# A fourth on-chip place for the attention tiles of a retention, soft-MoE and bilinear kernel

**Trace summary.** One profiled execution on the slowest core, in us unless ns is written; L12 is line 12 of the kernel. 1 busy time (PEld: TensorE's weight loads), 2 busy tenths in 40 slices (PEclk: granted clock), 3 DMA queues, 4 the chain that ended last, 5 costly groups with the idle time before them and its releaser, 6 DMA issues.

```text
span 413.4 us, 10207 instructions
## 1 busy us (share of the span) xinstructions
PE 378.1 (91%) x4215; PEld 273.2 (66%) x4215; DVE 170.9 (41%) x276; ACT 125.4 (30%) x246; POOL 168.7 (41%) x157
## 2 busy tenths in 40 slices
PE   1899989887989898999999999699799999989896
PEld 1778677766777677464545444478588888778775
DVE  1455465355535454350031001699733225432450
ACT  1022312221322133322343212322624434423342
POOL 1242322123232321754445420399744536754470
PEclk9999999999999999999999999789999999999999
DMA  8998999799989989778599990422214444434432
GB/s 264 341 319 275 369 363 363 233 364 355 351 266 380 394 310 356 296 281 331 208 400 421 419 380 5 86 71 96 96 45 150 176 175 176 160 116 175 177 120 101
DMA packets 38088, 102.93 MB, mean 249 GB/s; under 512 B 3552, under 2 KB 7968, under 8 KB 34208
## 3 DMA queue, kind: packets, MB, share of 16 engines
q1 hardware_dynamic: 38048, 102.34, 67.2%
HBM read 92.00 MB, written 10.32 MB: 248 GB/s over the span
## 4 chain that ended last, share of the span: by engine, by line
PE 69%; DMA 14%; SPq 5%; issue 4%; POOL 3%; DVE 3%; ACT 1%; ACTq 0%; DVEq 0%; POOLq 0%
PE psum L950 14%; PE psum L761 12%; PE psum L776 7%; PE psum L654 7%; DMA pkg_sb<-in_tiles 7%; DMA c_sb<-c_rows 7%; PE psum L620 6%; PE psum L681 5%; PE psum L918 4%; PE psum L640 3%; PE psum L667 3%; PE psum L716 3%; PE psum L692 2%; POOL feat L586 2%; SPq L502 2%
## 5 line engine op out<-in xcount | busy, mean ns | idle before, releaser
L586 POOL TENSOR_TENSOR feat<-c_sb 128x512 f32<-128x512 f32 x45 | 62.6, 1415 | 45.6 <-DMA c_sb<-c_rows 29.6
L542 POOL TENSOR_TENSOR pkg_sb<-pkg_sb,const_sb 128x512 f32<-128x512 f32 x36 | 37.6, 1044 | 105.7 <-DMA pkg_sb<-in_tiles 105.7
L1135 DVE TENSOR_TENSOR weights_t<-psum,const_sb 128x512 f32<-128x512 f32 x72 | 46.3, 685 | 41.1 <-PE psum L620 33.6
L950 PE MATMUL psum<-m_hi,feat_hi 128*128 128x512 f32 x144 | 56.5, 393 | 5.1 <-ACT out_sb L1117 3.5
L950 PE MATMUL psum<-m_hi,feat_lo 128*128 128x512 f32 x144 | 56.1, 390 | 0.0
L950 PE MATMUL psum<-m_lo,feat_hi 128*128 128x512 f32 x144 | 56.0, 389 | 0.0
L394 DVE TENSOR_TENSOR feat_lo<-feat,feat_hi 128x512 fp32r<-128x512 f32 x32 | 28.4, 887 | 60.3 <-ACT feat_hi L1085 58.4
L620 PE MATMUL psum<-pkg_sb 64*64 64x64 f32 (+1 forms) x1152 | 36.1, 259 | 17.2 <-DMA pkg_sb<-in_tiles 15.4
L620 PEld LDWEIGHTS psum<-pkg_sb 64*64 64x64 f32 x1152 | 29.4, 137 | 24.3 <-DMA pkg_sb<-in_tiles 17.2
L1085 ACT CAST feat_hi<-feat 128x512 fp32r<-128x512 f32 x45 | 27.7, 623 | 55.7 <-POOL feat L586 55.7
L654 PE MATMUL psum<-weights_t,pkg_sb 128*64 128x128 f32 x576 | 40.8, 283 | 1.8 <-issue 1.8
(11 more groups left out here) (126 smaller groups left out, 551.5 us busy)
## 6 DMA issues: line engine op xcount, KB each, us to landing
pkg_sb<-in_tiles SPq DMA_DIRECT2D x76, 256.0 KB, 5.5
pkg_sb<-in_tiles SPq DMA_DIRECT2D x32, 512.0 KB, 5.8
unit_a<-in_units SPq DMA_DIRECT2D x11, 1024.0 KB, 7.5
unit_x<-in_units SPq DMA_DIRECT2D x9, 1024.0 KB, 6.9
c_sb<-c_rows SPq DMA_DIRECT2D x36, 256.0 KB
out<-out_sb SPq DMA_DIRECT2D x36, 256.0 KB, 7.0
fold_raw<-in_fold SPq DMA_DIRECT2D x12, 512.0 KB, 7.4
unit_a<-in_units SPq DMA_DIRECT2D x12, 512.0 KB, 6.6
```

The costliest lines, as they stand in the source:

```text
L542: nc.gpsimd.tensor_tensor(v_nat(t).rearrange("p (h d) -> p h d", h=HEADS), v_nat(t).rearrange("p (h d) -> p h d", h=HEADS), decay.unsqueez ...
L586: nc.gpsimd.tensor_tensor(feat[:, k, :], c_sb[:, s, x, :], c_sb[:, s, y, :], ALU.mult).then_inc(feat_ready, 1)
L950: last = mm(psum[:, OUT + b, :], x, y, start=(at == 0 and m == 0), stop=(at == 4 and m == 2))
L1135: tt(weights_t[:, (2 * t + odd) % 4, :].rearrange("p (k b n) -> p k b n", k=2, b=2), psum[:, odd, :].rearrange("p (k b n) -> p k b n", k=2 ...
```

**Starting point.**

| what | value |
|---|---|
| median of 3 runs | 414.09 us (411.47 to 415.52) |
| the profiled execution, its own time | 415.16 us |
| its span in the profile | 413.4 us |
| TensorE (PE) busy | 378.1 us, 91% of the span |
| VectorE (DVE) / ScalarE (ACT) / GpSimd (POOL) busy | 170.9 / 125.4 / 168.7 us |
| moved by DMA | 102.93 MB, mean 249 GB/s |
| chain that ended last: PE / DMA / SyncE's queue | 69% / 14% / 5% of the span |
| first and last score matmuls (L620) start | 4.3 us, 158.1 us |

**Reference program.**

```python
# q, k, v: (8 batch, 8 heads, 576 positions, 64)
scores = q @ k.T / sqrt(64)
ret = scores * gamma[h] ** (i - j)     # 0 where i < j, no softmax
x = ret @ v                            # -> (4608 tokens, 512)

logits = x @ phi                       # (4608, 32 slots)
d = softmax(logits, over tokens);  slot_input = d.T @ x
slot_out[e] = relu(slot_input[e] @ w1[e]) @ w2[e]      # 8 experts, 512 x 1024
x = softmax(logits, over slots) @ slot_out

a, b = x @ fw1, x @ fw2                # 512 x 1024 each
out = ((a * b) @ w3) @ w_out           # 1024 x 1024, 1024 x 512
```

**Modification.** The attention tiles go round four places in place of three. The fourth is `unit_a[:, 6, :]`, 8 KB of every partition, which held expert unit 6 and was filled right behind the last tile's loads. The place of a tile is now counted over the whole kernel (`(9 g + t) % 4`) and no longer within a group (`t % 3`), and waits before a load name the tile four places back. The loads of a tile keep their sizes and their order, from the same contiguous block for each tile. Units 6, 7 and 8 now go to the three places that lie over `pkg_sb`, unit 9 to `unit_a[6]`, and each waits for one of the last four tiles.

```diff
+SLOTS_IN = 4
...
-        places = [("a", n) for n in range(7)] + [("x", n) for n in range(3)] + [("y", n) for n in range(2)]
+        places = [("a", n) for n in range(6)] + [("x", n) for n in range(3)] + [("a", 6)] + [("y", n) for n in range(2)]
...
+        def place_of(g, t):
+            return (g * TILES + t) % SLOTS_IN
+
+        def loads_of(g, t):
+            return ((g * TILES + t) // SLOTS_IN + 1) * 16
+
+        def tile_sb(g, t):
+            n = place_of(g, t)
+            return pkg_sb[:, n, :] if n < 3 else unit_a[:, 6, :]
...
         def nat_used(g, t):
 
-            if t >= 3:
-                return state_ready, g * STATES + (t - 2)
-            if t == 2:
-                return out_ready, g * TILES
-            return state_ready, g * STATES + (t - 1)
+            g0, t0 = divmod(g * TILES + t - SLOTS_IN, TILES)
+            if t0 == TILES - 1:
+                return out_ready, g0 * TILES + t0 + 1
+            return state_ready, g0 * STATES + t0 + 1
...
-                tile, again = g * TILES + t, not (is_first(g) and t < 3)
+                tile, again = g * TILES + t, not (is_first(g) and t < SLOTS_IN)
...
-                    sp.wait_ge(scores_ready[0], 2 * (g * TILES + t - 2))
-                    sp.wait_ge(scores_ready[1], 2 * (g * TILES + t - 2))
-                sp.dma_start(pkg_sb[:, t % 3, D:2 * D], rows(0, D)).then_inc(k_loaded[t % 3], 16)
+                    sp.wait_ge(scores_ready[0], 2 * (tile - SLOTS_IN + 1))
+                    sp.wait_ge(scores_ready[1], 2 * (tile - SLOTS_IN + 1))
+                sp.dma_start(tile_sb(g, t)[:, D:2 * D], rows(0, D)).then_inc(k_loaded[place_of(g, t)], 16)
                 if again:
 
-                    sp.wait_ge(out_ready, g * TILES + (t - 2))
+                    sp.wait_ge(out_ready, tile - SLOTS_IN + 1)
...
             for u in range(6, UNITS):
-                if u == 7:
-
-                    sp.wait_ge(state_ready, GROUPS * STATES - 1)
-                if u == 8:
-
-                    sp.wait_ge(state_ready, GROUPS * STATES)
+                if 6 <= u < 9:
+
+                    sp.wait_ge(state_ready, GROUPS * STATES + (u - 8))
```

More of the change, by code:

```diff
@@ L222, in build @@
         fold_loaded = sem("fold_loaded")
-        q_loaded = [sem(f"q_loaded{i}") for i in range(3)]
-        k_loaded = [sem(f"k_loaded{i}") for i in range(3)]
-        natural_loaded = [sem(f"natural_loaded{i}") for i in range(3)]
+        q_loaded = [sem(f"q_loaded{i}") for i in range(SLOTS_IN)]
+        k_loaded = [sem(f"k_loaded{i}") for i in range(SLOTS_IN)]
+        natural_loaded = [sem(f"natural_loaded{i}") for i in range(SLOTS_IN)]
         v_ready = sem("v_ready")
@@ L303, in build, with q_t, k_t, k_nat @@
         stored = [sem(f"stored{i}") for i in range(4)]
[L305 to L315, removed]
+        def place_of(g, t):
[5 more added lines that the diff above has]
+            return pkg_sb[:, n, :] if n < 3 else unit_a[:, 6, :]
+        def q_t(g, t):
+            return tile_sb(g, t)[:, 0:D].rearrange("p (a n) -> p a n", a=PAIRS)
+        def k_t(g, t):
+            return tile_sb(g, t)[:, D:2 * D].rearrange("p (a n) -> p a n", a=PAIRS)
+        def k_nat(g, t):
+            return tile_sb(g, t)[:, 2 * D:3 * D]
+        def v_nat(g, t):
+            return tile_sb(g, t)[:, 3 * D:4 * D]
         def shifted(base, at, *steps):
@@ L409, in load_tile @@
                 if again:
-                    sp.wait_ge(scores_ready[0], 2 * (g * TILES + t - 2))
-                    sp.wait_ge(scores_ready[1], 2 * (g * TILES + t - 2))
-                sp.dma_start(pkg_sb[:, t % 3, D:2 * D], rows(0, D)).then_inc(k_loaded[t % 3], 16)
+                    sp.wait_ge(scores_ready[0], 2 * (tile - SLOTS_IN + 1))
+                    sp.wait_ge(scores_ready[1], 2 * (tile - SLOTS_IN + 1))
+                sp.dma_start(tile_sb(g, t)[:, D:2 * D], rows(0, D)).then_inc(k_loaded[place_of(g, t)], 16)
                 if again:
-                    sp.wait_ge(out_ready, g * TILES + (t - 2))
-                sp.dma_start(pkg_sb[:, t % 3, 0:D], rows(D, D)).then_inc(q_loaded[t % 3], 16)
+                    sp.wait_ge(out_ready, tile - SLOTS_IN + 1)
+                sp.dma_start(tile_sb(g, t)[:, 0:D], rows(D, D)).then_inc(q_loaded[place_of(g, t)], 16)
                 if is_first(g) and t == 0:
@@ L423, in load_tile @@
                 if t < STATES:
-                    sp.dma_start(pkg_sb[:, t % 3, 2 * D:4 * D], rows(2 * D, 2 * D)).then_inc(natural_loaded[t % 3], 16)
+                    sp.dma_start(tile_sb(g, t)[:, 2 * D:4 * D], rows(2 * D, 2 * D)).then_inc(natural_loaded[place_of(g, t)], 16)
                 else:
-                    sp.dma_start(pkg_sb[:, t % 3, 3 * D:4 * D], rows(3 * D, D)).then_inc(natural_loaded[t % 3], 16)
+                    sp.dma_start(tile_sb(g, t)[:, 3 * D:4 * D], rows(3 * D, D)).then_inc(natural_loaded[place_of(g, t)], 16)
                 if is_first(g) and t <= SEAM:
@@ L534, in scale_v @@
             def scale_v(g, t):
-                pool.wait_ge(natural_loaded[t % 3], (g * 3 + (t // 3 + 1)) * 16)
+                pool.wait_ge(natural_loaded[place_of(g, t)], loads_of(g, t))
                 if t == SEAM:
-                    k = k_nat(t).rearrange("p (b n) -> p b n", b=2)
+                    k = k_nat(g, t).rearrange("p (b n) -> p b n", b=2)
                     second = const_sb[:, C_SEAM:C_SEAM + 2].unsqueeze(2).to_broadcast([P, 2, D // 2])
@@ L541, in scale_v @@
                 decay = const_sb[:, C_VDECAY + HEADS * t:C_VDECAY + HEADS * (t + 1)]
-                nc.gpsimd.tensor_tensor(v_nat(t).rearrange("p (h d) -> p h d", h=HEADS),
-                                        v_nat(t).rearrange("p (h d) -> p h d", h=HEADS),
+                nc.gpsimd.tensor_tensor(v_nat(g, t).rearrange("p (h d) -> p h d", h=HEADS),
+                                        v_nat(g, t).rearrange("p (h d) -> p h d", h=HEADS),
                                         decay.unsqueeze(2).to_broadcast([P, HEADS, HD]),
@@ L604, in scores @@
             def scores(g, t):
-                pe.wait_ge(k_loaded[t % 3], (g * 3 + (t // 3 + 1)) * 16)
-                pe.wait_ge(q_loaded[t % 3], (g * 3 + (t // 3 + 1)) * 16)
+                pe.wait_ge(k_loaded[place_of(g, t)], loads_of(g, t))
+                pe.wait_ge(q_loaded[place_of(g, t)], loads_of(g, t))
                 first = is_first(g) and t == 0
@@ L620, in scores @@
                             last = mm(psum[HD * half:HD * (half + 1), odd, P * a + lo:P * (a + 1)],
-                                      k_t(t)[rows, a, HD * half:HD * (half + 1)], q_t(t)[rows, a, lo:P],
+                                      k_t(g, t)[rows, a, HD * half:HD * (half + 1)], q_t(g, t)[rows, a, lo:P],
                                       start=True, stop=True)
@@ L639, in through_state @@
                         rows = slice(HD * odd, HD * (odd + 1))
-                        mm(out_of(a, odd, n), state_sb[rows, (t - 1) % 2, a, :], q_t(t)[rows, a, 0:n],
+                        mm(out_of(a, odd, n), state_sb[rows, (t - 1) % 2, a, :], q_t(g, t)[rows, a, 0:n],
                            start=(a < 2), stop=True, skip_group_check=True)
@@ L653, in through_scores @@
                             h = 2 * a + odd
-                            last = mm(out_of(a, odd), v_nat(t)[:, HD * h:HD * (h + 1)],
+                            last = mm(out_of(a, odd), v_nat(g, t)[:, HD * h:HD * (h + 1)],
                                       weights_t[:, (2 * t + odd) % 4, P * a:P * (a + 1)],
@@ L666, in state @@
                     a, r = h // 2, HD * (h % 2)
-                    last = mm(bank[r:r + HD, a, :], k_nat(t)[:, HD * h:HD * (h + 1)],
-                              v_nat(t)[:, HD * h:HD * (h + 1)],
+                    last = mm(bank[r:r + HD, a, :], k_nat(g, t)[:, HD * h:HD * (h + 1)],
+                              v_nat(g, t)[:, HD * h:HD * (h + 1)],
                               start=(t in (0, SEAM) and h < 2), stop=True, skip_group_check=True)
```

**Estimate beforehand.** The prediction took the attention stage as bounded by nearly always busy TensorE, with the chain of waits passing four times through tile loads. Gains of 2 us at the start and 5 us later took 414.1 to 407.0 us, range 402.5 to 412.

**Effect.** Run time went down by 0.94%.

The changed kernel took 411.81 us (median of 20 runs, 407.7 to 415.13) against 415.01 us (20 runs) of the kernel before beside it. The ratio is 0.9906, 95% interval 0.9884 to 0.9928: 3.9 us of 415 saved, between 3.0 and 4.8. (Ratios leave out executions in the chip's slower state, so they differ a little from the 3.2 us between the two medians.) Measured again in a later session, beside an experiment on the same chip, it was 409.61 against 415.25 us, ratio 0.9871 (0.9827 to 0.9916), 5.4 us. The intervals overlap; the change is faster by about 1%, in the first measurement about half of the 7 us forecast.

The account below looks back on a forecast made before the run.

Parts of the forecast that it names:

- 2 us at the start: First group's start: tile 3 loads without a wait, so 2 us of the 9.65 us load stretch come back.
- 5 us in the later groups: Groups two to four: tile-load waits and part of their follow-ups go, 1.5 to 2 us each, 5 us together.
- A fourth place carries 1 MB: Attention stage: 1 MB, 2.8 us at 365 GB/s, moves from stretches with spare load time to short ones.
- Behind the stage TensorE is full: After the attention stage: TensorE is busy 84.71 of 85 us, so an earlier start shifts the rest whole.
- unit 6 can wait: Unit loads behind the tiles: unit 6, now behind a wait, is not needed until well after it.
- The rival: Where DMA is full, deeper queue delays every load, unit loads come late: 2 us lost, 416 us; no separate chance given.
- faster by over 1%: Whole kernel: the outcome held most likely, chance 0.70, against 0.26 for within 1% and 0.04 for slower by over 1%.
- the 28.2 us of stretches on the load in the chain of waits: Attention stage: tile loads on the chain, 28.2 us; the gain must be less, as most of that overlaps matmuls.

**Why the prediction was right in its direction and too large.**

The main cause of the measured gain: with a fourth place TensorE no longer waits for tiles' loads in groups two to four. In the three-place kernel those waits are 5.1 us in TensorE's gaps from 25 us on, in the changed kernel 0, and the attention stage ends 3.1 us earlier in the profile; everything behind keeps its length (251.9 and 251.7 us). With three places and the new unit order the time stayed at ratio 0.9974, beside 0.9871 of the full change on the same chip, so it is the place, not the units. What kept the gain at about half of the forecast is the delivery of TensorE's own instructions. They come by the same DMA in blocks of 16 KB, about 250 matmuls and weight loads each, and TensorE stands still where a block is late: 4.3 us in all before, 6.9 after.

The forecast was a sum of two terms, 2 us at the start and 5 us in the later groups. The profile splits the measured gain at the first values product of group two: group one lost 1.0 us and the later groups won 4.1 (0.5 lost and 5.2 won in a second execution).

- *2 us at the start, as tile 3 is loaded without a wait.* This is the step that failed: a gain was put there, and 1.0 us was lost. The early load only queued in front of others: tile 1's values product starts 1.15 us later (17.72 in place of 16.57 us) and tile 3's at the same time (23.98, 24.03). Then the loads that the fourth place lets go early fill DMA from 26 to 30 us (397 GB/s in place of 323), the next block of instructions starts 3.8 us after the crossing from one block to the next in place of 2.7, and TensorE stands still for 1.29 us where it had not paused. Four traces with four places have that pause at 1.29 to 1.57 us, four with three places at 0 to 0.47; among them is a pair with 12.6 MB of other loads moved out of the stage, in which four places have 397 GB/s and 1.57 us there, three 283 GB/s and 0.47 us. The load of tile 3 alone does not make it: with only that load held back as before, the pause was 1.57 us and the kernel took 412.59 us, ratio 0.9942 (0.9904 to 0.9981), perhaps 1 us slower than with it free. The prediction did say that DMA is already busy at the start, but counted no cost of filling it.
- *5 us for the later groups, as the waits for tiles and part of their follow-ups go.* The mechanism was right, the size a little too large: the waits went completely, 5.1 us, and 4.1 were won (5.2 in the second execution), as the block pauses there rose from 4.3 to 5.6 us (4.6 in the second). The rise is in the blocks in which the old kernel had waited for a tile: three pauses, at their ends, grew by 2.6 us in sum (from 0, 0.29 and 0.98 to 0.53, 1.18 and 2.15 us). The other pauses of these groups changed places and came to 1.3 us less, and they differ as much between two executions of one kernel. A wait inside a block had given the next block time to arrive; without it TensorE comes to the end of a block sooner (5.9 us after the crossing on average, pauses left out, 6.2 before), while the packet on average starts no later (3.1 us after it, 3.3 before). That these pauses are uncovered and not new delay is read from the traces, no run isolates it. That the pauses come from full DMA is shown, with one execution of each kernel: with 12.6 MB less in the stage the packets start after 1.8 us, the pauses fall from 6.9 to 1.6 us, and the stage ends at 151.8 us in place of 158.4. The forecast left the small waits of the old profile for which it names no cause (2.2, 1.8 and 0.9 us) out of the sum, as if they were fixed.
- *A fourth place carries 1 MB from stretches where DMA has time to spare to those where it is short.* Right, and shown: DMA rose from 323 to 397 GB/s in the slack stretch from 26 to 30 us, and in the full one from 86 to 103 us TensorE rose from 13.64 to 15.72 us busy. The price of the first was not foreseen. When 12.6 MB of other loads were taken out of the stage, three and four places ended it within 0.2 us of each other (151.61 and 151.80 us), and TensorE waited for no tile with three. The place is worth something because DMA is full, not because three are too few for a load's way.
- *Behind the stage TensorE is full and an earlier start moves the rest whole; unit 6 can wait.* Right: 85.00 of 85 us busy, the remainder within 0.2 us.
- *The rival: a deeper queue only makes all loads land later, 416 us.* Right in group one, where the time was lost, and wrong as a whole: the median 256 KB tile load lands after 7.0 us in place of 5.5, but it is issued a tile earlier, which outweighs that in groups two to four. The unit loads, which the rival had come late, cost nothing that could be seen (251.9 and 251.7 us behind the stage).

So 2 forecast at the start came out as 1.0 lost, and 5 in the later groups as 4.1, which is the 3.1 us of the profile. The 20 runs say 3.9, between 3.0 and 4.8, and executions of one kernel differ by more (407.7 to 415.13 us). The 411.81 us lie at the upper edge of the forecast's range. What the forecast held most likely, faster by over 1%, is left open by both intervals (0.9884 to 0.9928 and 0.9827 to 0.9916); the second ratio itself, 0.9871, is beyond 1%, the first, 0.9906, is not.

**What to carry to other kernels.**

Another buffer for a stream of loads paid here where DMA alternated between full and slack, and nothing that could be seen where it was at leisure. Its worth was about the consumer's waits for that stream (5.1 us), not the 28.2 us of stretches on the load in the chain of waits. And the slack that it fills is not free: something else may have lived on it, here the fetch of instructions. Before crediting a removed wait in full, look at what it covers: on an engine with thousands of instructions the fetch of its instructions goes over the same DMA engines, and small waits that the profile names "issue", in the middle of a loop and at equal distances in the instruction stream, are its sign. Here they shrank when less was moved beside them, not when more was buffered.

**What the runs showed of the hardware.**

- TensorE stops at the crossing from one 16 KB instruction block to the next when the packet is late: up to 2.15 us, resuming 1.2 to 1.6 us after the packet has landed, at the same instruction in different kernels (the 5192nd matmul or weight load: 0.98 us before, 2.15 changed, 1.33 in a second execution, 1.42 with three places and the new unit order, none with the fold and first-unit loads put behind the stage).
- The packet that brings a block starts after the crossing, by 3.1 to 3.3 us on average with DMA's share at 0.93 and by 1.8 to 2.0 us at 0.76 to 0.78. (The Trainium skill, "DMA: Bandwidth & Descriptors", section "Queues, rings and completion order", paragraph "Arbitration", has each DMA engine go round the queues that have work, a packet at a time. No run here shows that rule by itself; the lag's growth with the load goes with it.)
- With loads of 2 KB and 4 KB a partition DMA reached 399 and 392 GB/s from 46 to 62 and from 86 to 103 us in the changed kernel, where the kernel before had 361 and 365. In the third full stretch, 126 to 142 us, it was 376 against 380.
